# Best open score by a tree of maxima, and products of w2 with the embeddings inside the search rounds

**Trace summary.** The page is one execution under the profiler, slowest core; times in us unless marked ns, Lnnn a source line. Parts: engine busy times, 40 slices in busy tenths (PEclk is TensorE's granted clock), DMA queues, the critical chain, the costliest instruction groups (busy, mean ns, idle before and its releaser), DMA issues. The chain is left out here.

```text
span 1908.9 us, 35980 instructions
## 1 busy us (share of the span) xinstructions
PE 1424.3 (75%) x11222; PEld 1156.4 (61%) x11223; DVE 1100.7 (58%) x2832; ACT 645.7 (34%) x961; POOL 329.6 (17%) x404
## 2 busy tenths in 40 slices
PE   1659969724333343466999999999289999999997
PEld 0223337513333233465888888888279999999996
DVE  0113413256677787594666777776565665666663
ACT  0101112155411011002555555555344444444442
POOL 1000000000000000003344444443212222222222
PEclk8779989755555555557999999999699999999999
DMA  9755557488622212002111222232511111111110
GB/s 182 229 197 176 186 158 237 136 290 287 219 88 66 88 66 88 24 1 77 34 46 47 68 87 87 88 87 82 149 42 49 51 50 45 45 50 46 45 45 4
DMA packets 91721, 192.88 MB, mean 101 GB/s; under 512 B 10469, under 2 KB 59642, under 8 KB 89844
## 3 DMA queue, kind: packets, MB, share of 16 engines
q1 hardware_dynamic: 76356, 146.98, 24.6%
q0 software_dynamic: 15296, 45.00, 7.7%
HBM read 138.02 MB, written 56.28 MB: 102 GB/s over the span
## 5 line engine op out<-in xcount | busy, mean ns | idle before, releaser
L1360 PE MATMUL two_psy<-down_high,two_hT 128*128 x1472 | 360.1, 273 | 1.2 <-DVE two_hT L1503 1.2
L1343 PE MATMUL two_psh<-two_xT,up_high 128*128 128x256 f16 x1472 | 358.9, 274 | 0.9 <-DVE two_xT L1512 0.9
L1360 PE MATMUL one_psy<-down_high,one_hT 128*128 (+1 forms) x1280 | 317.1, 276 | 1.0 <-DVE one_hT L1503 1.0
L1343 PE MATMUL one_psh<-one_xT,up_high 128*128 128x256 f16 x1280 | 314.2, 274 | 0.8 <-DVE one_xT L1512 0.8
L1343 PE MATMUL two_psh<-two_xT,up_low 128*128 128x256 f16 x736 | 201.3, 274 | 0.0
L1360 PE MATMUL two_psy<-down_low,two_hT 128*128 x736 | 200.7, 273 | 0.0
L622 PE MATMUL greedy_psx<-greedy_reached,greedy_best_open 128*88 128x77 bf16 (+1 forms) x672 | 67.6, 272 | 165.6 <-DVE greedy_reached L697 165.6
L1360 PE MATMUL one_psy<-down_low,one_hT 128*128 (+1 forms) x640 | 176.7, 276 | 0.0
L1343 PE MATMUL one_psh<-one_xT,up_low 128*128 128x256 f16 x640 | 175.3, 274 | 0.0
L622 PEld LDWEIGHTS greedy_psx<-greedy_reached,greedy_best_open 128*88 128x88 bf16 x672 | 55.6, 187 | 173.0 <-DVE greedy_reached L697 173.0
L1503 DVE TENSOR_TENSOR two_hT<-two_hid,two_hT 128x1024 f16<-128x1024 f32 x92 | 112.4, 1221 | 82.9 <-ACT two_hT L1407 82.9
(11 more groups left out here) (269 smaller groups left out, 2611.9 us busy)
## 6 DMA issues: line engine op xcount, KB each, us to landing
stage<-in_moe_w SPq DMA_DIRECT2D x64, 1024.0 KB, 5.4
two_xg<-x_scratch SPq DMA_DIRECT2D x46, 265.0 KB, 2.8
zr<-z_scratch SPq DMA_DIRECT2D x20, 512.0 KB, 3.9
u_scratch<-ut SPq DMA_DIRECT2D x20, 512.0 KB, 2.9
z_scratch<-zt SPq DMA_DIRECT2D x21, 480.0 KB
uc<-u_scratch SPq DMA_DIRECT2D x21, 480.0 KB
xt<-in_x SPq DMA_DIRECT2D x21, 468.0 KB
y_scratch<-yt SPq DMA_DIRECT2D x21, 468.0 KB
```

Source lines behind the costliest of these rows:

```text
L1343: last = nc.tensor.matmul(psh[:, j, :], weights.up[a][:, bass.ds(e, 1), k * F + j * P:k * F + (j + 1) * P].rearrange("p o f -> p (o f)"), ...
L1360: last = nc.tensor.matmul(psy[:, q, 0:W], hT[s][:, a, j, q * P:(q + 1) * P], weights.down[b][:, bass.ds(e, 1), j, 0:W], start=(j == 0 and ...
```

**Starting point.**

| | us |
|---|---|
| median of 3 runs (lowest to highest) | 1902.02 (1901.57 to 1906.11) |
| the profiled execution, its span | 1910.7, 1908.9 |
| PE, DVE, ACT, POOL busy in the span | 1424.3, 1100.7, 645.7, 329.6 |
| load of one expert's transposed w2, issue to landing: shortest, median, longest | 5.3, 5.4, 8.3 |
| DVE's wait for the weight sums after phase 1 (L780) | 5.2 |
| of it, PE's wait for ScalarE's scan (L649) | 1.4 |

**Reference program.**

```python
def _moe_ref(x, w_gate, w1, w2):          # N, D, E, F = 9984, 256, 8, 1024
    logits = x @ w_gate
    cap = N // E
    order = np.argsort(-logits.flatten())
    for idx in order:
        tok, e = (int(idx) // E, int(idx) % E)
        if assigned[tok] >= 0 or counts[e] >= cap:
            continue
        assigned[tok] = e
        counts[e] += 1
    ...
        h = np.maximum(x[mask] @ w1[e], 0.0)
        out[mask] = h @ w2[e]

def _moe2_ref(x, expert_emb, tau, w1, w2):
    ...
    logits = xn @ en.T / tau              # en: the normalized embeddings
    expert_idx = np.argmax(logits, axis=1)
    ...
```

**Modification.**

`best_open` finds the maximum over 8 experts by three halvings with elementwise maxima instead of a reduction by token, and finds the choice by weighing the equality flags (2 for the first half of the experts, plus 4 minus the index) and three halvings again. The 16 products for an expert's w2 are issued in 8 pieces, one after each of the rounds 3 to 10 of phase i for expert i, and the last expert's after the last phase. The transposed w2 has two load buffers; a load waits for the products of two experts before. TensorE's loops over the phases are written out.

```diff
--- before.py
+++ after.py
@@ -555,6 +555,8 @@
         reached = sb("reached", [P, J, C], BF16)
         best, pick, key, hi, lo, taken, pre, rank, zero, home = (
             sb(n, [P, C]) for n in ("best", "pick", "key", "hi", "lo", "taken", "pre", "rank", "zero", "home"))
+        four, two = sb("four", [P, E // 2, C]), sb("two", [P, E // 4, C])
+        weights.turned.append(sb("turned1", [P, 2 * F]))
         sgn, bits, half_i = (sb(n, [P, C], I32) for n in ("sgn", "bits", "half"))
         tie = sb("tie", [P, C], BF16)
         avail = sb("avail", [P, C])
@@ -586,6 +588,7 @@
         block = ctx.enter_context(nc.Block())
         CROSSES = ROUNDS + 1
         SCALED_AFTER = 2
+        GATE_FROM = ROUNDS - F // P
 
         @block.sync
         def _(sp):
@@ -632,6 +635,8 @@
 
                     pe.wait_ge(judged, i * ROUNDS + (r + 1))
                     nc.tensor.matmul(psa[:, :], huge[:, :], hit[:, :], start=True, stop=True).then_inc(united, 1)
+                    if r >= GATE_FROM:
+                        weights.gate_product(pe, i, r - GATE_FROM, gate_w, psq)
                 cross(i, ROUNDS, 2)
                 pe.wait_ge(spread_ok, i + 1)
                 nc.tensor.matmul(psc[:, :, :], onesf[:, :], spread[:, :, :], start=True, stop=True).then_inc(total, 1)
@@ -639,17 +644,13 @@
                 nc.tensor.matmul(pst[:, 0, :], trib[:, :], tie[:, :], start=True, stop=True)
                 nc.tensor.matmul(pst[:, 1, :], ones[:, :], tie[:, :], start=True, stop=True).then_inc(tie_counted, 1)
 
-            def phase_and_gate(i):
+            for i in range(E - 1):
+                if i == SCALED_AFTER:
+                    pe.wait_ge(weights.scanned, weights.scans)
+                    nc.tensor.matmul(pss[:, :, :], ones_p[:, :], weights.sums[:, :, :], start=True, stop=True).then_inc(summed, 1)
                 phase(i)
-                weights.gate_products(pe, i, gate_w, psq)
-
-            with pe.Fori(0, SCALED_AFTER) as i:
-                phase_and_gate(i)
-            pe.wait_ge(weights.scanned, weights.scans)
-            nc.tensor.matmul(pss[:, :, :], ones_p[:, :], weights.sums[:, :, :], start=True, stop=True).then_inc(summed, 1)
-            with pe.Fori(SCALED_AFTER, E - 1) as i:
-                phase_and_gate(i)
-            weights.gate_products(pe, E - 1, gate_w, psq)
+            for j in range(F // P):
+                weights.gate_product(pe, E - 1, j, gate_w, psq)
 
         @block.vector
         def _(dve):
@@ -657,7 +658,6 @@
             step = Chain(dve, chain_sem)
             over_e = lambda t: t[:, :].rearrange("p (o c) -> p o c", o=1).broadcast_to([P, E, C])
             over_c = lambda t: t[:, :].rearrange("p (e o) -> p e o", o=1).broadcast_to([P, E, C])
-            by_token = lambda t: t[:, :, :].rearrange("p e c -> p c e")
 
             dve.wait_ge(const_in, 16 * 8)
             step(V.memset(ones[:, :], 1.0))
@@ -677,11 +677,18 @@
 
             def best_open():
 
-                step(V.tensor_reduce(best[:, :], by_token(work), AX.X, ALU.max))
+                H, Q = E // 2, E // 4
+                step(V.tensor_tensor(four[:, :, :], work[:, 0:H, :], work[:, H:E, :], ALU.max))
+                step(V.tensor_tensor(two[:, :, :], four[:, 0:Q, :], four[:, Q:H, :], ALU.max))
+                step(V.tensor_tensor(best[:, :], two[:, 0, :], two[:, 1, :], ALU.max))
                 step(V.tensor_tensor(ohf[:, :, :], work[:, :, :], over_e(best), ALU.is_equal))
-                step(V.tensor_tensor(ohf[:, :, :], ohf[:, :, :], over_c(prt), ALU.mult))
-                step(V.tensor_reduce(pick[:, :], by_token(ohf), AX.X, ALU.max))
-                step(V.scalar_tensor_tensor(pick[:, :], pick[:, :], 1.0, avail[:, :], ALU.add, ALU.mult))
+
+                step(V.scalar_tensor_tensor(four[:, :, :], ohf[:, 0:H, :], 2.0, ohf[:, H:E, :], ALU.mult, ALU.max))
+                step(V.scalar_tensor_tensor(four[:, :, :], four[:, :, :], float(H),
+                                            prt[:, 0:H].rearrange("p (e o) -> p e o", o=1).broadcast_to([P, H, C]), ALU.mult, ALU.add))
+                step(V.tensor_tensor(two[:, :, :], four[:, 0:Q, :], four[:, Q:H, :], ALU.max))
+                step(V.tensor_tensor(pick[:, :], two[:, 0, :], two[:, 1, :], ALU.max))
+                step(V.scalar_tensor_tensor(pick[:, :], pick[:, :], 1.0 - E, avail[:, :], ALU.add, ALU.mult))
                 step(V.tensor_scalar(pick[:, :], pick[:, :], -1.0, None, ALU.add))
 
             def split(h):
@@ -925,13 +932,13 @@
         self.up = [sb(f"up_{n}", [P, E, 2 * F], F16) for n in ("high", "low")]
         self.down = [sb(f"down_{n}", [P, E, F // P, D + E], F16) for n in ("high", "low")]
         self.stage = [sb(f"stage{s}", [P, 2 * F]) for s in range(2)]
-        self.turned = sb("turned", [P, 2 * F])
+        self.turned = [sb("turned0", [P, 2 * F])]
         self.sums, self.norm = sb("square_sums", [P, 4, E]), sb("norm", [P, 4])
         self.scale, self.inverse = sb("weight_scale", [P, 4], I32), sb("weight_inverse", [P, 4], I32)
         self.result = sb("result_scale", [P, 2])
         self.stage_in = [sem(f"stage_in{s}") for s in range(2)]
         self.scanned, self.high_done, self.low_done = sem("scanned"), sem("weight_high"), sem("weight_low")
-        self.scales_ok, self.turned_in = sem("scales_ok"), sem("turned_in")
+        self.scales_ok, self.turned_in = sem("scales_ok"), [sem(f"turned_in{s}") for s in range(2)]
         self.gate_made, self.gate_scaled = sem("gate_made"), sem("gate_scaled")
         self.rounds = rounds_
         self.scans = 2 * 2 * E
@@ -980,24 +987,24 @@
     def turned_loads(self, eng, turned):
 
         for e in range(E):
-            if e:
-                eng.wait_ge(self.gate_made, e)
-            eng.dma_start(self.turned[:, :].rearrange("p (k f) -> p k f", k=2),
-                          turned[e].rearrange("(k p) f -> p k f", p=P)).then_inc(self.turned_in, 16)
-
-    def gate_products(self, pe, e, gate_w, out):
-
-        pe.wait_ge(self.turned_in, 16 * e + 16)
-        for j in range(F // P):
-            for k in range(2):
-                last = self.nc.tensor.matmul(out[:, bass.ds(e, 1), j, :].rearrange("p o e -> p (o e)"),
-                                             self.turned[:, k * F + j * P:k * F + (j + 1) * P], gate_w[:, k, :],
-                                             start=(k == 0), stop=(k == 1))
-        last.then_inc(self.gate_made, 1)
+            if e >= 2:
+                eng.wait_ge(self.gate_made, e - 1)
+            eng.dma_start(self.turned[e % 2][:, :].rearrange("p (k f) -> p k f", k=2),
+                          turned[e].rearrange("(k p) f -> p k f", p=P)).then_inc(self.turned_in[e % 2], 16)
+
+    def gate_product(self, pe, e, j, gate_w, out):
+
+        if j == 0:
+            pe.wait_ge(self.turned_in[e % 2], 16 * (e // 2 + 1))
+        for k in range(2):
+            last = self.nc.tensor.matmul(out[:, e, j, :], self.turned[e % 2][:, k * F + j * P:k * F + (j + 1) * P], gate_w[:, k, :],
+                                         start=(k == 0), stop=(k == 1))
+        if j == F // P - 1:
+            last.then_inc(self.gate_made, 1)
 
     def gate_high(self, act, out):
         act.wait_ge(self.gate_made, E)
-        self.nc.scalar.activation(self.turned[:, 0:E * F // P * E], out[:, :, :, :].rearrange("p e j g -> p (e j g)"), ACT.Copy,
+        self.nc.scalar.activation(self.turned[0][:, 0:E * F // P * E], out[:, :, :, :].rearrange("p e j g -> p (e j g)"), ACT.Copy,
                                   scale=self.factor(0, 1)).then_inc(self.gate_scaled, 1)
         act.wait_ge(self.gate_scaled, 1)
         self.nc.scalar.copy(self.gate_place(0), self.gate_part()).then_inc(self.gate_scaled, 1)
@@ -1008,7 +1015,7 @@
         pool.wait_ge(self.gate_scaled, 3)
 
     def gate_part(self):
-        return self.turned[:, 0:E * F // P * E].rearrange("p (k g) -> p k g", g=E)
+        return self.turned[0][:, 0:E * F // P * E].rearrange("p (k g) -> p k g", g=E)
 
     def gate_place(self, part):
         return self.down[part][:, :, :, D:D + E].rearrange("p e k g -> p (e k) g")
```

**Outcome.** The kernel now needs 0.64% less time.

| | before | after |
|---|---|---|
| median, us (lowest to highest) | 1901.8 (1901.39 to 1906.11) | 1889.9 (1886.55 to 1896.26) |
| ratio after / before, 95% interval | | 0.9936 [0.9915, 0.9956] |
| profiled execution, us | 1910.7 | 1886.75 |
| its span, us | 1908.9 | 1884.9 |

The kernel is faster by 11.9 us. The two profiled executions differ by twice as much, but 10 us of that lie ahead of anything that the change touches: the first load of transposed w2 is issued at 377.06 us before and at 367.00 us after. So stages are compared here from that load on. Each number of the table is a difference of two times in the trace.

A forecast was written before the change was run, and what follows sets the result against it. Bound: the greedy assignment's VectorE-TensorE chain, closed by the embedding products. Phases 2 to 6 (8.7 us) plus the end (12.6 us) give 21.3 us, less 2 to 3 us for expert 2's load, net about 19: 1883 us, range 1866 to 1892.

The forecast's parts named there:

- the likeliest case: Whole kernel: net gain of about 19 us, to 1883 us; chance 0.91 for faster by over 0.3%.
- The tree gives 1.7 us in each of phases 2 to 6: Greedy assignment, `best_open` by halvings: 4.59 us replaced by about 2.85 us per phase, 8.7 us over five phases.
- It gives nothing in phases 0 and 1, where the scan ends last: Phases 0 and 1: the cheaper `best_open` gains nothing, because TensorE already waits there for ScalarE's scan.
- At the end of the block 12.6 us, since a second buffer removes a load and one expert's products from behind phase 6: Block's end: only the last 7 us of products and the scaling remain after phase 6; 10.9 + 1.7 = 12.6 us gained.
- the 10.9 us forecast for them: Block's end: part of the 12.6 us gain, apart from the 1.7 us by which VectorE's own end shortens.
- The tree's 1.7 us: Block's end: VectorE's end gets shorter by 1.7 us through the cheaper `best_open`, part of the 12.6 us.
- One eighth of an expert's products, a piece, hides in a search round: Inside a round: a piece of 0.87 us should fit into TensorE's 1.22 us of idle time before the first product.
- The strongest case for a slower kernel: Phases 2 to 6: unhidden pieces delay 40 rounds by 0.87 us, 35 us, giving 1918 us; chance of slower 0.04.
- The pieces could raise the granted clock: Rounds: busier TensorE could lift the granted clock from 0.5 and shorten the rounds further; no size given.
- The load of expert 2 moves into the scan and costs 2 to 3 us: Scan of the weights: 1 MB more loaded there may cost 2 to 3 us, set against the gains.

**Why the prediction held, and which of its terms was too small.**

The main cause of the measured gain is that the block of the greedy assignment gets 8.5 us shorter in its phases 2 to 6, through the cheaper `best_open`, and 11.6 us shorter at its end, and gives back 6.2 us in the scan of the weights, because more loads of transposed w2 now run beside the scan. The kernel went from 1901.8 to 1889.9 us, 11.9 us less, where 19 us less was the likeliest case. The time lies inside the range of 1866 to 1892 us, near its slow end; the interval of the ratio, 1886 to 1893 us, reaches just past it.

- *The tree gives 1.7 us in each of phases 2 to 6.* Right. These phases went from 279.48 to 270.97 us, 8.5 us for 8.7 forecast. With only the tree added to the kernel before they took 270.78 us and the kernel 0.9947 of its time; with only the old reductions put back into the changed kernel they took 279.49 us.
- *It gives nothing in phases 0 and 1, where the scan ends last.* Right. With only the tree added, VectorE's wait for the weight sums grew from 5.2 to 9.8 us with the scan nearly as before (129.5 for 128.65 us): what the phases saved went into that wait. In the changed kernel the wait is 11.8 us, but there the scan is 6.2 us longer, and VectorE starts 2.9 us later, behind expert 1's load that is now issued at the start.
- *At the end of the block 12.6 us, since a second buffer removes a load and one expert's products from behind phase 6.* Right but for one microsecond: the end went from 22.64 to 11.02 us. With the old reductions put back into the changed kernel it took 11.75 us, so the products and loads alone give the 10.9 us forecast for them; no run parts the second buffer from the pieces. The tree's 1.7 us came in short: one of VectorE's last operations took 1.21 us instead of 0.25 us beside a GpSimd operation.
- *One eighth of an expert's products, a piece, hides in a search round.* Right. It took 1.00 us (0.87 us forecast), and 0.36 us of the 1.22 us of idle TensorE were left; a round took 3.40 us before and after. The strongest case for a slower kernel, that every piece delays its round, is out with this.
- *The pieces could raise the granted clock.* They didn't: 0.5, the lower level, before and after, with the first product of a round at 0.81 us in both.
- *The load of expert 2 moves into the scan and costs 2 to 3 us.* This is the term that was mis-sized, and no row stood behind its size: the scan grew by 6.2 us. The step missed two loads. With the products inside the rounds, those of expert 1 are done 19 us before the scan ends, so expert 3's load is released into the scan too; and with a second buffer expert 1's load is issued at the start, ahead of the first load of weights, instead of in the middle. With the loads of experts 2 and 3 alone held back the changed kernel's scan took 132.6 us for 134.7 us; with expert 1's load in its old place as well it took 129.4 us, close to the 128.65 us of before, with the pieces and the written-out loops still in. Two loads that nothing reads, added to the kernel before, lengthened its scan to 133.5 us and the kernel to 1.0022 of its time.

On the loads the Trainium skill bears, page "DMA: Bandwidth & Descriptors", section "Issuing engines are not separate DMA queues": DMAs issued by different engines run on the same 16 DMA engines and interleave there. The trace agrees: two more loads issued by GpSimd lengthen a scan whose loads SyncE issues, from 128.65 to 133.46 us.

What stays open is the difference between 14.7 us, by which the changed kernel's trace is shorter from the first load on, and the 11.9 us of the medians; a second comparison gave a ratio of 0.9916, about 16 us. Executions of one kernel spread over 9 to 14 us in these runs, and the part ahead of the changed block alone differs by up to 10 us between profiled executions. The split of the 6.2 us between the load of expert 1 at the start (about 3 us) and those of experts 2 and 3 (about 2 us together, or 4 us against the 136.57 us that the scan took with the old reductions put back) rests on single profiled executions and is good to a microsecond or two. That the scan's loads cost the kernel time is shown by the traces' stages and by the two unused loads; the changed kernel's times with these loads moved and with the loads as before, 1886.5 and 1882.93 us, are too close to show it.

**What to carry to other kernels.**

A second buffer doesn't only take a wait away, it releases transfers earlier: list which loads now run where, and ask whether that stretch is one that another stream of loads sets the end of. When producers are moved forward, follow the release that hangs on them too, one step further than the buffer in question: here the earlier products of expert 1 also let the load of expert 3 into the scan. A reduction over a strided axis of eight is worth trying as halvings: two reductions and a multiplication, 4.59 us, became seven elementwise operations of 2.76 us.

**What was not expected of the hardware.**

A VectorE elementwise operation with two inputs in SBUF took nearly five times as long beside a GpSimd elementwise operation that reads SBUF. At the end of the changed block the same operation (128 x 88, L807) took 1.21 us and ended 0.10 us after GpSimd's, which started 0.04 us earlier and took 1.15 us, as it does alone; in the kernel before, where the two didn't meet, VectorE's took 0.25 us. With the old `best_open` put back it again missed GpSimd's operation and took 0.25 us, which is why the block's end grew there by 0.7 us instead of 1.7. The four traces in which they meet give 1.21 to 1.22 us. The Trainium skill states this on the page "SBUF — State Buffer", section "Who interferes with whom": a VectorE instruction with two SBUF inputs contends with a GpSimd instruction that reads SBUF. The trace agrees, 1.21 against 0.25 us.

A load of 1 MB, put into a stretch where the DMA was already busy for 0.8 of the time, lengthened it by some 1 to 2 us only, and by some 3 us where it stood in front of the first transfer that the chain waits for.
